# The values product of a step moved ahead of the next step's scores, and the feed-forward units cut anew over the steps

## The edit

`values(g)` is taken out of step g and put at the head of step g+1, directly ahead of `scores(g+2)`; `x_high` and `x_low` follow it on ScalarE and VectorE. A step now has two runs of units instead of three: one ahead of `turn_probs`, one behind it. The first step of group 0 has two units ahead and none behind; every other first step of four has the last down unit of the group before (unit 19) ahead and units 0 and 1 behind. After the last step come `values(23)` and unit 19 of group 4.

```diff
-        PARTS = (cut(0, 2, 4, 6), cut(6, 8, 10, 12), cut(12, 14, 16, 18), cut(18, 18, 19, 20))
+        CUTS = (2, 5, 8, 11, 14, 16, 19)
...
         def ffn_of(g):
-            return ((g - FIRST) // PPB, PARTS[(g - FIRST) % PPB]) if g >= FIRST else (0, NONE)
+            gr, i = (g - FIRST) // PPB, (g - FIRST) % PPB
+            if g == FIRST:
+                return [(0, n) for n in range(CUTS[0])], []
+            if i == 0:
+                return [(gr - 1, n) for n in range(CUTS[-1], UNITS)], [(gr, n) for n in range(CUTS[0])]
+            a, b, c = CUTS[2 * i - 2:2 * i + 1]
+            return [(gr, n) for n in range(a, b)], [(gr, n) for n in range(b, c)]
+
+        LAST_UNITS = [(GROUPS - 2, n) for n in range(CUTS[-1], UNITS)]
...
             def step(g):                      # TensorE
-                gr, parts = ffn_of(g)
+                ahead, behind = ffn_of(g)
                 if g in SUM_TURN:
                     turn_sums(SUM_TURN[g], g)
+                if g > FIRST:
+                    values(g - 1)
                 if g + 1 < STEPS:
                     scores(g + 1)
-                for n in parts[0]:
+                for gr, n in ahead:
                     unit(gr, n)
                 turn_probs(g)
-                for n in parts[1]:
-                    unit(gr, n)
-                values(g)
-                for n in parts[2]:
+                for gr, n in behind:
                     unit(gr, n)
...
             def step(g):                      # ScalarE
...
-                for n in parts[0]:
+                if g > FIRST:
+                    x_high(g - 1)
+                for gr, n in ahead:
                     unit(gr, n)
-                if not parts[0]:
-                    hidden_hi(gr, KF - 1)
                 if g + 1 < STEPS:
                     exps(g + 1)
                 turned_probs(g)
-                for n in parts[1]:
-                    unit(gr, n)
-                x_high(g)
-                for n in parts[2]:
+                for gr, n in behind:
                     unit(gr, n)
...
             def step(g):                      # VectorE
-                gr, parts = ffn_of(g)
-                if not parts[0]:
-                    hidden_lo(gr, KF - 1)
+                ahead, behind = ffn_of(g)
+                if g > FIRST:
+                    x_low(g - 1)
                 if g + 1 < STEPS:
                     mask_max(g + 1)
-                for n in parts[0]:
+                for gr, n in ahead:
                     unit(gr, n)
...
-                for n in parts[1]:
+                for gr, n in behind[:1]:
                     unit(gr, n)
                 if g + 1 < STEPS:
                     invert(g + 1)
-                x_low(g)
-                for n in parts[2]:
+                for gr, n in behind[1:]:
                     unit(gr, n)
...
-                if n == UPS and gr == GROUPS - 1:
+                if n == UPS:
                     hidden_lo(gr, KF - 1)     # and hidden_hi on ScalarE
...
             for g in range(FIRST, STEPS):
                 step(g)
+            values(STEPS - 1)                 # x_high, x_low on the others
+            for gr, n in LAST_UNITS:
+                unit(gr, n)
```

More of the change, by code:

```diff
@@ L388, in program @@
         STEPS = GQ
-        def cut(a, b, c, d):
-            return range(a, b), range(b, c), range(c, d)
-        PARTS = (cut(0, 2, 4, 6), cut(6, 8, 10, 12), cut(12, 14, 16, 18), cut(18, 18, 19, 20))
-        NONE = ((), (), ())
         FIRST = PPB
+        CUTS = (2, 5, 8, 11, 14, 16, 19)
         KEY_MAX = {2 * PPB + i: PPB + i for i in range(PPB)}
@@ L1038, in _ @@
                 step(g)
+            x_high(STEPS - 1)
+            for gr, n in LAST_UNITS:
+                unit(gr, n)
             gr = GROUPS - 1
@@ L1410, in _ @@
                 step(g)
+            x_low(STEPS - 1)
+            for gr, n in LAST_UNITS:
+                unit(gr, n)
             early_choice()
```

## The program it belongs to

```python
# 1. attention: 2 x 8 heads, 768 positions, head size 64; each query sees its
#    window (|i-j| < 16) and 24 block summaries (max of keys, mean of values)
scores_all = np.concatenate([masked(scale * q @ k.T), scale * q @ k_sum.T + np.log(32)], axis=-1)
a = np.exp(scores_all - scores_all.max(-1, keepdims=True))
a = a / (a.sum(-1, keepdims=True) + 1e-9)
x = heads_to_columns(a @ np.concatenate([v, v_sum], axis=2))       # 1536 x 512
# 2. feed-forward: three up products, their maximum, one down product
h = np.maximum(np.maximum(x @ w1, x @ w2), x @ w3)                 # 1536 x 768
x = h @ w_out
# 3. a routed layer: skip score, arg-max of 8 experts, two products per token
logits = xc @ w_gate
y = gate * (np.maximum(xc @ w1[e], 0.0) @ w2[e]);  out[do_compute] = xc + y
```

## The kernel as it stood

| what | us |
|---|---|
| time, median of 3 runs (lowest, highest) | 499.88 (499.03, 500.46) |
| span of the profiled execution | 497.3 |
| TensorE busy | 457.2 (92%) |
| VectorE, ScalarE, GpSimd busy | 224.5, 177.0, 73.1 |
| idle of TensorE ahead of up-unit matmuls, all groups; of it ended by VectorE's low part of the weights | 2.8; 1.9 |
| two up units in a row (27.11 to 30.09), 24 matmuls | 2.98, so 0.12 from start to start |
| granted TensorE clock there and from 129.87 to 170.00 | 1.00 |

### Profiler output for the unedited kernel

One profiled execution on the slowest core, in us unless ns is written; L12 is line 12 of the kernel. 1 busy time (PEld: TensorE's weight loads), 2 busy tenths in 40 slices (PEclk: granted clock), 3 DMA queues, 4 the chain that ended last, 5 costly groups with the idle time before them and its releaser, 6 DMA issues. The chain is left out here.

```text
span 497.3 us, 10298 instructions
## 1 busy us (share of the span) xinstructions
PE 457.2 (92%) x3478; PEld 393.9 (79%) x3479; DVE 224.5 (45%) x564; ACT 177.0 (36%) x462; POOL 73.1 (15%) x81
## 2 busy tenths in 40 slices
PE   1899899999999999999999999599999999997993
PEld 1588889988998999899899978377777877675772
DVE  5867834462443344343325736353222222646351
ACT  2776533434333333334213432112221222455340
POOL 0301722220011000000000001011111111110111
PEclk9999999999999999999999999799999999999998
DMA  8997124300301220200127020911111111016200
GB/s 273 331 302 244 58 63 145 124 29 28 112 28 53 63 78 27 101 1 1 39 90 297 22 103 27 358 43 43 42 42 42 42 42 37 4 38 265 112 0 2
DMA packets 20674, 46.70 MB, mean 94 GB/s; under 512 B 3756, under 2 KB 7468, under 8 KB 20640
## 3 DMA queue, kind: packets, MB, share of 16 engines
q1 hardware_dynamic: 18240, 39.99, 23.7%
q0 software_dynamic: 2400, 6.24, 3.8%
HBM read 37.89 MB, written 9.96 MB: 96 GB/s over the span
## 5 line engine op out<-in xcount | busy, mean ns | idle before, releaser
L669 PE MATMUL bank<-x_hi,w_hi 128*128 128x256 f32 x432 | 127.4, 295 | 2.8 <-DVE w_lo L1149 1.9
L669 PE MATMUL bank<-x_hi,w_lo 128*128 128x256 f32 x432 | 122.1, 283 | 0.0
L669 PE MATMUL bank<-x_lo,w_hi 128*128 128x256 f32 x432 | 122.0, 283 | 0.0
L669 PEld LDWEIGHTS bank<-x_hi,w_hi 128*128 128x128 f32 x432 | 82.4, 191 | 7.1 <-DVE w_lo L1149 2.5
L669 PEld LDWEIGHTS bank<-x_lo,w_hi 128*128 128x128 f32 x432 | 82.6, 191 | 0.0
L669 PEld LDWEIGHTS bank<-x_hi,w_lo 128*128 128x128 f32 x432 | 82.4, 191 | 0.0
L1621 POOL TENSOR_TENSOR probs<-probs,rowinv 128x480 f32<-128x480 f32 x24 | 23.7, 988 | 189.9 <-DVE rowinv L1134 189.9
L1664 POOL DMA_INDIRECT rows<-x_rows,index_next x16 | 16.8, 1051 | 188.2 <-DVE index_next L1357 118.6
L1006 ACT ACTIVATE up<-bank 128x512 f32<-128x512 f32 x28 | 16.7, 598 | 77.7 <-PE bank L784 60.6
L970 ACT COPY h_a<-bank 128x256 f32<-128x256 f32 x36 | 13.4, 373 | 85.4 <-PE bank L669 85.4
L794 PE MATMUL pair<-e_hi,u_hi 128*128 x88 | 37.2, 423 | 6.4 <-DVE u_lo L1352 6.4
(11 more groups left out here) (241 smaller groups left out, 805.5 us busy)
## 6 DMA issues: line engine op xcount, KB each, us to landing
e_raw<-experts_dram SPq DMA_DIRECT2D x24, 512.0 KB, 7.1
w_raw<-ffn_w_dram SPq DMA_DIRECT2D x7, 768.0 KB, 13.2
v_w<-v_dram SPq DMA_DIRECT2D x24, 192.0 KB, 3.2
k_all<-k_all_dram SPq DMA_DIRECT2D x8, 400.0 KB, 4.9
q_t<-q_dram SPq DMA_DIRECT2D x24, 128.0 KB, 4.1
x_rows<-y_rows SPq DMA_DIRECT2D x12, 256.0 KB, 2.8
out_dram<-y_rows SPq DMA_DIRECT2D x12, 256.0 KB, 2.9
v_nat<-v_nat_dram SPq DMA_DIRECT2D x3, 512.0 KB, 8.3
```

Of the source, the lines that this page charges most:

```text
L669: mm = pe.matmul(ring_of(gr, n)[:, 0:GT], w_parts[a][:, f, (w * KD + k) * P:(w * KD + k + 1) * P], x_parts[c][:, gr % XS, k, :], start=i = ...
```

## Expected

TensorE was taken to bound the kernel throughout. Fewer product changes (-1.7 us), a new wait (+2.15) and shorter weight waits (-0.8) summed to -0.35 us: 499.5 us, range 497.8 to 501.5.

## Timing with the edit

The kernel now needs 0.73% more time.

The changed kernel takes 503.54 us (median of 5 runs, 502.35 to 504.13), the kernel before 499.54 us beside it. The ratio is 1.0073, with a 95% interval of 1.0047 to 1.0099: slower by 2.3 to 4.9 us. The profiled executions have spans of 502.3 and 497.3 us. These two executions are a little further apart than the medians.

The account below looks back on a forecast made before the run.

Parts of the forecast that it names:

- the first wait: First step, no unit behind turn_probs(4): values(4) waits for ScalarE's copy, ending at 32.59 us; about 2.15 us.
- what a change between fp32 products and fp32r units costs: TensorE, all groups: 0.09 us in, 0.10 out; fewer changes gain 1.7 us together.
- A steady cycle of four steps: Groups with tails: 11 fp32 islands become 12, losing four entries and gaining an exit; 0.26 us gained per group.
- the waits for the low weights in the first group: Units in group 0 wait 1.9 us; later start and pair values and scores ahead of units hide about 0.8 net.
- values(4) then waits about 2.15 us: First step: the product loses its two covering units; entered in the sum as 2.15 us lost.
- later cover was enough: Later groups: two units behind turn_probs are still longer than ScalarE's queue, so no wait was added.
- The slow side that was named, 501.8 us,: Weight splitting pushed back as a whole, ScalarE's queue late at each group's first step: about 501.8 us; slower overall 0.17.

Follow-up runs that it names:

- the covered kernel: Changed kernel with units 2 and 3 behind the first step's turn_probs and GpSimd normalising step 7 before the last slice's low part: 495.3 us, ratio 0.9891.

## Afterwards

### Why the prediction was wrong

**Forecast and outcome.** The forecast was 499.5 us and most likely no change, with a range up to 501.5; measured were 503.54 us, slower by 0.73%. The main cause: in the first group the change opens two waits of TensorE, 2.15 us at the first values product and 2.75 us at turn_probs(7), and behind each TensorE runs for about 3.4 us at 1.2 instead of 2.4 GHz (granted clock 0.83 over 10 us, where it was 1.00). With both covered, and the order of the change kept in all other steps, the kernel took 495.3 us beside 500.61 us of the kernel before, 0.989.

The account from scores(5) to values(23), from the traces of the kernel before, the changed one and the one with both waits covered:

| term | us | how read |
|---|---|---|
| idle time of TensorE, changed against before | +3.02 | 6.26 against 3.24, the waits that the timeline lists behind the first unit (0.65 us ahead of it in all three) |
| low clock, twice | +2.69 | what is left of changed against covered: 7.29 longer, of it 4.60 idle time |
| the new order itself | -2.26 | what is left of covered against before: 3.84 shorter, of it 1.58 idle time |
| sum | +3.45 | 223.56 - 220.11 |

The two middle rows are remainders, so they also hold what moving two units in the covered kernel costs. The rows give the low clock a little more: behind the first wait 17 starts take 3.53 us (33.85 to 37.38) where 17 at 0.12 take 2.0, so 1.5 us.

**Right: what a change between fp32 products and fp32r units costs, and that the change saves by it.** The prediction took 0.09 us on the way in and 0.10 us on the way out and found 1.7 us; the order is worth 2.26 us in the account above. One reason why it was short: a transposing piece of the tail that stands alone costs no more than one ahead of turn_probs (0.14 us, and 0.08 for the slower first matmul of the next unit, against 0.22 us), so parting the tails was nearly free. A steady cycle of four steps saves 0.49 us where 0.26 was forecast.

**Right: the first wait; that it fits to the hundredth is luck.** It was worked out from ScalarE's queue as 2.15 us and is 2.15 us. The working let TensorE be free 0.35 us after the start of turn_probs(4) and the product start with the end of ScalarE's copy. The profile counts idle time only from 0.60 us after that start, and the product starts 0.26 us behind the copy (32.07 to 32.33). The two offsets (0.25 and 0.26 us) cancel. Also right: the waits for the low weights in the first group fall by 0.8 us (1.90 to 1.09).

**Failed: the sum stopped at the wait.** The step "values(4) then waits about 2.15 us" was entered as 2.15 us and nothing for what follows a wait. Behind it the granted clock was 0.83 over 10 us, where it had been 1.00. With the same wait filled by 18 matmuls whose product is overwritten, the values product came just as late, the clock stayed at 1.00, the stretch from scores(5) to values(23) was 1.44 us shorter, and the kernel took 500.53 us instead of 503.54. The kernel before with nothing changed but this one product put uncovered took 503.51 us, and its stretch was 3.47 us longer, although its wait is only 2.15 us. In this stretch a low clock costs 1.3 to 1.5 us (2.69 for two by the account; 1.44 by the filled wait; 1.5 by the rows).

The Trainium skill, "TensorE: Matmul & The Clock Gate", section "What's actually happening", says that the gate lets through either half of the pulses or all of them, 1.2 or 2.4 GHz, and that the block which decides does not start its count with the kernel. The trace agrees with the two levels: in the changed kernel the granted clock is 0.50 from 34 to 37 us and 1.00 from 38 to 40, with 0.21 us from start to start in the one and 0.12 us in the other. It also agrees with the second sentence: with the same idle times, 0.88 and 1.11 us with 0.69 us of work between, the clock fell in one profiled execution (0.83 over 30 to 40 us) and not in another (1.00). Two executions can't show what decided it.

**Failed: the second wait was not seen.** The prediction looked at what each first step of a group does to `values`, and held that later cover was enough. But the new cuts also move turn_probs in the last step of a group: before, it stood behind all 18 up units, now behind 16. They also move unit 13, with which ScalarE makes the high part of the last weight slice, behind turn_probs(6), where it stood ahead of it. In the first group GpSimd starts on the low part of that slice at 59.10 us instead of 54.87 (this move and the first wait both push it back) and works on it for 3.70 us, ahead of the normalising that turn_probs(7) waits for. That is 2.75 us of idle time and a low clock. With the two GpSimd operations turned round, and nothing else, the kernel took 499.63 us beside 500.61 of the kernel before, 0.9975. The size of the second wait hardly follows that of the first: it is 2.76 us with the first filled by matmuls, and 2.77 us with the first cut to 1.99 us. How much of it is due to turn_probs(7) standing earlier and how much to the late slice is not shown, and a kernel in which the first wait alone is covered was not run.

**The slow side that was named, 501.8 us,** rested on late weight splitting in group 0 and on ScalarE's queue in every group. The second did not happen: from group 1 to values(23) the changed kernel has no wait that the trace lists. The first did in part. The units' waits for the weights fell, but the last slice was split 4.2 us later, and its delay reached TensorE by another way, through GpSimd's normalising. The prediction had no term for that way. Two waits of the kernel before in group 1 (0.20 and 0.87 us) are gone as well.

**Open.** The 3.45 us of this stretch stand against a difference of 4.0 us between the medians, and of 5.0 us between the two spans. The rest lies in the routed layer, which the change does not touch. There TensorE waits about 6 us for the first expert in both kernels. In the kernel before, the matmuls behind that wait run at the higher clock again after 3.5 us, in the changed one after 5.8 us, and the lead of the kernel before grows by 1.0 us. Around 460 us it grows by another 1.1 us, of which 0.4 is a longer wait; there the clock is 0.83 over 10 us in the changed kernel and 1.00 in the one before. Whether this follows from the shift or is chance was not tried. The run with the filled wait came out 1.3 us below its forecast, and its first expert took 1.3 us less than that of the changed kernel. Putting ScalarE's copy of the first step ahead of its exponentials gained next to nothing (502.7 us): most of the wait came back one product later, where scores(6) waited 1.11 us for VectorE's keys.

### What to carry to other kernels

When a product loses its cover in a single step, price the wait and the clock behind it: here 2.15 us of idle time in one of 24 steps cost 3.5 us between the first scores and the last values product. Check every consumer that a new division moves, not only the one the change is about, against the queues of all engines in the stage where these are fullest (here the first group, in which the weights are split). Before giving up an order that lost, look whether the loss sits in a few prologue steps: the same order with two steps put right went from 1.0073 to 0.9891.

### What the hardware showed beyond that

Useless work can be faster than waiting. Eighteen matmuls whose product nobody reads took the kernel from 503.54 to 500.53 us. Only 1.44 us of that lies in the stretch from scores(5) to values(23), where the clock behind the filled wait stayed high; the two traces put most of the rest in the routed layer, where nothing was changed.

GpSimd can hold VectorE up. Placing the keys takes VectorE 0.55 us (L1111 at 32.12 us), and 3.65 us at 53.10 us, while GpSimd works from 52.82 to 56.34 on a weight slice:

```profile
32.12 0.55 DVE L1111 TENSOR_TENSOR k_w<-k_all 128x384 f32<-128x384 f32 x1
...
53.10 3.65 DVE L1111 TENSOR_TENSOR k_w<-k_all 128x384 f32<-128x384 f32 x1
```

The Trainium skill, "GPSIMD Engine Reference", section "Key points", says that GpSimd shares its SBUF interfaces with VectorE and that VectorE instructions with two SBUF inputs contend with it. The trace agrees: this one reads its window of keys as both inputs, and took 6.6 times as long. It did not set the outcome here (scores(8) waited 0.27 us for it).
